# A batch's attention in two places of a group instead of three

### What does this kernel compute?

```python
for t in range(S):
    kt, vt, rt = (k[:, :, t], v[:, :, t], r[:, :, t])
    cur = np.einsum('bhd,bhe->bhde', u[None] * kt, vt)
    y[:, :, t] = np.einsum('bhd,bhde->bhe', rt, state + cur)
    state = w[None, :, :, None] * state + np.einsum('bhd,bhe->bhde', kt, vt)

x = y.transpose(0, 2, 1, 3).reshape(B * S, H * D)     # 3072 x 384
h = x @ w_in                                          # first network
sp = np.where(h > 20.0, h, np.log1p(np.exp(np.minimum(h, 20.0))))
x = (h * np.tanh(sp)) @ w_out
h = np.maximum(x @ w2_in, 0.0)                        # second network
out = (h * h) @ w2_out
```

### What does the change do?

From batch 3 of tile 1 on (`by_batch`, 17 batches; the batches before keep their form), a group has two places. Behind the ups stand the crosses, the outers and the scores of all four units (`batch_first`). Behind the second down stand the values of all four units and the transposes of the batch before. The scores of units 0 and 1 fill a_ps, those of units 2 and 3 fill b_ps; the outer products of all four go to h_ps[0], so TensorE first waits until ScalarE has read the third up's result there, and the first up of the next group waits for the state updates. VectorE masks two units with one instruction of 512 columns; a second buffer for masked scores (at2_sb) lies in a part of x2_sb that is free at that time. ScalarE's rounding of the transposed batch (`round_x`) moves between the second and third `round_g` of a group.

```diff
--- before.py
+++ after.py
@@ -105,6 +105,9 @@
 
         kp_sb = x2_flat[:, (X2SLOTS - 1) * KT * TOK:(X2SLOTS - 1) * KT * TOK + 2 * PAIRS * CHUNK]
         kp_sb = kp_sb.rearrange("p (i a t) -> p i a t", i=2, a=PAIRS)
+
+        at2_sb = x2_flat[:, ((X2SLOTS - 1) * KT + 2) * TOK:((X2SLOTS - 1) * KT + 3) * TOK]
+        at2_sb = at2_sb.rearrange("p (u i t) -> p u i t", u=2, i=2)
 
         room = x2_sb[:, :, :, :].rearrange("p a b c -> p (a b c)")
 
@@ -214,11 +217,26 @@
 
             return not (isinstance(j, int) and UNITS * j + u < UNITS + AHEAD)
 
+        def by_batch(j, u):
+
+            return not (isinstance(j, int) and UNITS * j + u < UNITS + 3 * PAIRS)
+
+        def at_slot(j, u):
+
+            if by_batch(j, u) and u % PAIRS >= 2:
+                return at2_sb[:, u % PAIRS - 2, :, :]
+            return at_sb[:, u % 2, :, :]
+
         def banks(j, u):
 
 
 
             b, p = divmod(u, PAIRS)
+            if by_batch(j, u):
+                both = (a_ps, b_ps)[p // 2]
+                at0 = 2 * CHUNK * (p % 2)
+                return ([both[:, at0 + i * CHUNK:at0 + (i + 1) * CHUNK] for i in range(2)],
+                        h_ps[0][:, 2 * HD * p:2 * HD * (p + 1)], y_ps)
             if padded(j, u):
                 both = (b_ps, a_ps)[u % 2]
                 return ([both[:, i * CHUNK:(i + 1) * CHUNK] for i in range(2)],
@@ -280,7 +298,7 @@
         def turns_early(j, i):
 
             now, passed = batch_at(j, i)
-            return bool(passed) and (now is None or i == 2 or is_start(j) and i == 0)
+            return bool(passed) and is_start(j) and i == 0
 
         block = ctx.enter_context(nc.Block())
 
@@ -585,7 +603,7 @@
                 nc.scalar.activation(t_sb[:, i, :], t_sb[:, i, :], ACT.Sin, scale=2.0,
                                      bias=math.pi / 4).then_inc(sine, 1)
 
-            def mlp1_group(j, i, passed=None, slices=()):
+            def mlp1_group(j, i, passed=None, slices=(), turned=None):
 
                 group = range(GROUP * i, GROUP * (i + 1))
                 for m, f in enumerate(group):
@@ -601,7 +619,9 @@
                 for f in group:
                     sin(j, f)
                 nc.scalar.preload_act_table_set("silu_and_others")
-                for f in group:
+                for m, f in enumerate(group):
+                    if turned and m == 2:
+                        round_x(*turned)
                     round_g(j, f)
 
             def first_groups():
@@ -686,20 +706,16 @@
                 for i in range(1 if is_start(j) else 0, GROUPS - 1):
                     slices = ((12,), (13,), (14,), (15,)) if is_start(j) and i == 1 else ()
                     passed = batch_at(j, i)[1]
-                    mlp1_group(j, i + 1, passed if turns_early(j, i) else None, slices)
-                    if passed and not turns_early(j, i):
-                        round_x(*passed)
+                    mlp1_group(j, i + 1, None, slices, passed)
                 passed = batch_at(j, GROUPS - 1)[1]
                 if last_tile(j):
                     for f in range(GROUP):
                         relu_step(j + 1, f, f > 0)
                 else:
-                    mlp1_group(j + 1, 0)
+                    mlp1_group(j + 1, 0, turned=passed)
                 dst = x2_sb[:, at(0 if last_tile(j) else j), :, :]
                 for c in reversed(range(KT)):
                     copy_out(j, dst, c, ROOT_HALF)
-                if passed:
-                    round_x(*passed)
 
             mlp1_tile(0)
             with act.Fori(1, TILES - 2) as j:
@@ -914,6 +930,18 @@
                 for i in range(2):
                     op = nc.vector.tensor_tensor(at_sb[:, u % 2, i, :], banks(j, u)[0][i], mask[:, :], ALU.mult)
                 op.then_inc(masked, 1)
+
+            def mask_pair(j, u):
+                n = UNITS * j + u
+                dve.wait_ge(unit, n + 2)
+                if isinstance(n, int) and n == UNITS + 3 * PAIRS:
+                    dve.wait_ge(av, n)
+                elif not (isinstance(n, int) and n < UNITS + 4 * PAIRS):
+                    dve.wait_ge(av, n - 2)
+                dst = (at_sb[:, :, :, :], at2_sb)[u % PAIRS // 2].rearrange("p u i t -> p (u i) t")
+                both = (a_ps, b_ps)[u % PAIRS // 2][:, :].rearrange("p (i t) -> p i t", i=4)
+                nc.vector.tensor_tensor(dst, both, mask[:, :].unsqueeze(1).broadcast_to([P, 4, CHUNK]),
+                                        ALU.mult).then_inc(masked, 2)
 
             def update_state(j, u):
                 b, p = divmod(u, PAIRS)
@@ -1077,9 +1105,9 @@
                     if early:
                         rest_x(*passed)
                     if now:
-                        mask_scores(*units[0])
-                        mask_scores(*units[1])
-                        for u in units[0:2]:
+                        mask_pair(*units[0])
+                        mask_pair(*units[2])
+                        for u in units:
                             if keeps_state(*u):
                                 update_state(*u)
                     if following:
@@ -1096,12 +1124,6 @@
                             round_w2(GROUP * (i - 1) + f)
                         else:
                             gated(tile, f)
-                    if now:
-                        mask_scores(*units[2])
-                        mask_scores(*units[3])
-                        for u in units[2:4]:
-                            if keeps_state(*u):
-                                update_state(*u)
                     if following:
                         make_k_hats(*following)
                         diag_sum(*following)
@@ -1247,6 +1269,22 @@
                 for m in (u, u + 1):
                     unit_scores(j, m).then_inc(unit, 1)
 
+            def batch_first(j, b, gates):
+
+                first = PAIRS * b
+                units = range(first, first + PAIRS)
+                pe.wait_ge(hats, BATCH * j + b + PAIRS)
+                pe.wait_ge(x_rest, BATCH * j + b - 1)
+                pe.wait_ge(masked, UNITS * j + first)
+                pe.wait_ge(h_used, gates)
+                for u in units:
+                    unit_cross(j, u)
+                if keeps_state(j, first):
+                    for u in units:
+                        unit_outer(j, u)
+                for u in units:
+                    unit_scores(j, u).then_inc(unit, 1)
+
             def unit_first(j, u):
 
                 unit_ready(j, u)
@@ -1273,7 +1311,7 @@
                 pe.wait_ge(masked, n + 1)
                 for i in range(2):
                     h = 2 * p + i
-                    op = nc.tensor.matmul(y[:, h * HD:(h + 1) * HD], at_sb[:, u % 2, i, :],
+                    op = nc.tensor.matmul(y[:, h * HD:(h + 1) * HD], at_slot(j, u)[:, i, :],
                                           loaded(j, b)[:, VN0 + h * HD:VN0 + (h + 1) * HD],
                                           start=tile0, stop=True, skip_group_check=True)
                 op.then_inc(av, 1)
@@ -1394,6 +1432,10 @@
                     skip = 2 if is_start(j) and i == 0 else 0
                     for m in range(skip, GROUP):
                         f = GROUP * group + m
+                        prior = batch_at(j, i - 1)[0] if i else None if is_start(j) or last else (j + 1, 1)
+                        if m == 0 and prior and by_batch(prior[0], PAIRS * prior[1]) and \
+                                keeps_state(prior[0], PAIRS * prior[1]):
+                            pe.wait_ge(state, 2 * (UNITS * prior[0] + PAIRS * (prior[1] + 1) ))
                         if tile is not j and last:
 
                             pe.wait_ge(w_rest_pool, FT - W1_DVE + f + 1)
@@ -1425,20 +1467,19 @@
                         continue
                     first = PAIRS * now[1] if now else None
                     if now:
-                        pair_first(now[0], first)
+                        if is_start(j) and i == 1:
+                            pe.wait_ge(state, 2 * (UNITS + first))
+                        batch_first(*now, FT * tile + GROUP * group + 3)
                     down_step(j, GROUP * i)
                     down_step(j, GROUP * i + 1)
                     if now:
-                        unit_last(now[0], first)
-                        unit_last(now[0], first + 1)
-                        pair_first(now[0], first + 2)
+                        for u in range(first, first + PAIRS):
+                            unit_last(now[0], u)
+                    if passed:
+                        pe.wait_ge(x_rest, BATCH * passed[0] + passed[1])
+                        transposes(*passed)
                     down_step(j, GROUP * i + 2)
                     down_step(j, GROUP * i + 3)
-                    if now:
-                        unit_last(now[0], first + 2)
-                        unit_last(now[0], first + 3)
-                        if passed and not turns_early(j, i):
```

(1 more changed line is left out.)

### Where does the old version spend its time?

One profiled execution on the slowest core, in us unless ns is written; L12 is line 12 of the kernel. 1 busy time (PEld: TensorE's weight loads), 2 busy tenths in 40 slices (PEclk: granted clock), 3 DMA queues, 4 the chain that ended last, 5 costly groups with the idle time before them and its releaser, 6 DMA issues.

```text
span 945.6 us, 13522 instructions
## 1 busy us (share of the span) xinstructions
PE 936.8 (99%) x4779; PEld 787.5 (83%) x4779; DVE 405.7 (43%) x753; ACT 491.9 (52%) x849; POOL 288.9 (31%) x232
## 2 busy tenths in 40 slices
PE   8999999999999999999999999999999999999998
PEld 6878888888888888888878887888888888888887
DVE  7856755565555555554344632213112113122110
ACT  3387667666666666667787833233233323323322
POOL 6782611111111212220002456333323333233322
PEclk9999999999999999999999999999999999999999
DMA  7442111111111211110201310000000000000000
GB/s 297 181 140 112 51 51 51 51 51 51 50 50 50 75 76 50 50 50 1 101 1 33 101 33 1 1 33 0 0 33 0 0 33 0 34 0 0 34 1 33
DMA packets 9685, 46.29 MB, mean 49 GB/s; under 512 B 1200, under 2 KB 1328, under 8 KB 6704
## 3 DMA queue, kind: packets, MB, share of 16 engines
q1 hardware_dynamic: 9648, 45.82, 13.5%
HBM read 41.09 MB, written 4.72 MB: 48 GB/s over the span
## 4 chain that ended last, share of the span: by engine, by line
PE 91%; DVE 2%; ACT 2%; issue 1%; POOL 1%; DMA 1%; SPq 0%; DVEq 0%; POOLq 0%; ACTq 0%
PE acc L1307 26%; PE h L1294 13%; PE h L1296 13%; PE h L1295 13%; PE acc L1311 13%; PE y_ps L1276 3%; PE y_ps L1231 2%; PE b_ps L1198 2%; PE a_ps L1198 2%; PE h L1146 1%; DVE hidden L947 1%; POOL w_sb L426 1%; PE a_ps L1218 1%; ACT hidden L579 1%; PE b_ps L1167 1%
## 5 line engine op out<-in xcount | busy, mean ns | idle before, releaser
L1307 PE MATMUL acc<-g_sb,w_sb 128*128 128x512 f32 x1152 | 296.6, 392 | 1.2 <-ACT g_sb L553 1.2
L1307 PEld LDWEIGHTS acc<-g_sb,w_sb 128*128 128x128 f32 x1152 | 213.5, 188 | 44.2 <-ACT g_sb L553 1.4
L1294 PE MATMUL h<-x_sb,w_sb 128*128 (+1 forms) x576 | 227.2, 394 | 0.6 <-ACT hidden L573 0.6
L1296 PE MATMUL h<-x_sb,w_sb 128*128 (+1 forms) x576 | 224.4, 390 | 0.0
L1295 PE MATMUL h<-x_sb,w_sb 128*128 (+1 forms) x576 | 224.3, 389 | 0.0
L434 POOL TENSOR_TENSOR g_sb<-hidden,g_sb 128x512 fp32r<-128x512 f32 x96 | 123.5, 1288 | 241.1 <-ACT g_sb L553 241.1
L964 DVE SCALAR_TENSOR_TENSOR hidden<-h,hidden 128x512 f32<-128x512 f32 x96 | 66.4, 692 | 293.3 <-ACT hidden L645 280.0
L645 ACT ACTIVATE hidden<-h 128x512 f32<-128x512 f32 x96 | 57.4, 598 | 252.1 <-PE h L1296 252.1
L1311 PE MATMUL acc<-g_sb,w_sb 128*128 128x512 f32 x576 | 163.2, 391 | 0.3
L553 ACT ACTIVATE g_sb<-hidden 128x512 fp32r<-128x512 f32 x192 | 117.1, 625 | 57.5 <-PE acc L1311 53.1
L1311 PEld LDWEIGHTS acc<-g_sb,w_sb 128*128 128x128 f32 x576 | 107.7, 188 | 24.2 <-POOL g_sb L434 1.8
(11 more groups left out here) (131 smaller groups left out, 874.1 us busy)
## 6 DMA issues: line engine op xcount, KB each, us to landing
ring<-loads SPq DMA_DIRECT2D x21, 1152.0 KB, 5.1
x_sb<-weights SPq DMA_DIRECT2D x16, 384.0 KB, 6.0
ring<-weights SPq DMA_DIRECT2D x16, 384.0 KB, 3.1
out<-x_sb SPq DMA_DIRECT2D x5, 768.0 KB, 3.3
hidden<-loads SPq DMA_DIRECT2D x1, 1152.0 KB, 9.6
x_sb<-loads SPq DMA_DIRECT2D x1, 1152.0 KB, 11.7
out<-ring SPq DMA_DIRECT2D x3, 256.0 KB, 2.0
ring<-loads SPq DMA_DIRECT2D x1, 640.0 KB, 5.5
```

Source lines behind the costliest of these rows:

```text
L1294: nc.tensor.matmul(h_ps[i][:, :], wt[0], xs[0], start=k == 0, stop=False)
L1296: op = nc.tensor.matmul(h_ps[i][:, :], wt[1], xs[0], start=False, stop=k == KT - 1)
L1307: nc.tensor.matmul(acc[c][:, :], w_sb[:, part, f, DM + c * P:DM + (c + 1) * P], g_sb[:, i, 0, :], start=f == 0 and part == 0, stop=False)
```

### How long did it take before?

| | |
|---|---|
| median of three runs | 948.3 us |
| profiled execution, own time | 947.52 us |
| its span | 945.6 us |
| PE matmul busy | 936.8 us (99%) |
| DVE / ACT / POOL busy | 405.7 / 491.9 / 288.9 us |
| granted TensorE clock | 1.0 |
| PE's share of the chain that ended last | 91% |
| down matmuls (L1307 and L1311), busy | 296.6 and 163.2 us |
| up matmuls (L1294, L1295, L1296), busy | 227.2, 224.3, 224.4 us |

### What happened to the run time?

Run time went up by 0.57%.

The changed kernel is slower. Against 947.84 us for the kernel before, it took 954.36 us (median of 8 executions, 950.2 to 969.49); the ratio is 1.0057, with a 95% interval from 1.0039 to 1.0075. The ratios leave out the execution of 969.49 us and are not quotients of the medians. Timed twice more, on a chip with the kernel before beside it, it took 950.90 us (ratio 1.0043, 1.0029 to 1.0056) and 950.68 us (1.0037, 1.0023 to 1.0051). So 3 to 3.5 us are lost every time; the first timing took some 3.5 us more than these two, which is taken up last.

What follows compares the result with a forecast made beforehand. TensorE was taken to bound the kernel; 2.7 to 4.4 us saved over 17 batches plus perhaps 0.4 us from uncut ups, about 3.7 us, gave 944.3 us, range 942.0 to 947.6.

Steps and rivals of the forecast that it cites:

- TensorE bounds the kernel: Where the change acts, TensorE waits once, 0.6 us in 405 us; only changes to its own stream move the end.
- ScalarE's third read: New wait before the crosses; the read ends 0.68 us before the ups end, so it should be met, little to spare.
- Transposes that no longer cut the ups of every third group: In every third group's ups: no longer cut by transposes, they give perhaps 0.4 us more.
- One change between small and large matmuls less: On TensorE, in each of 17 batches: saves 0.16 to 0.26 us a batch, 2.7 to 4.4 us in all.
- coming back to large matmuls: Six downs right behind attention take 1.47 us, undisturbed 1.38: the return costs 0.09 us.
- changing over from the values: Second place's cross, outer and scores take 1.72 us against 1.65 behind the ups: 0.07 us goes in the change-over.
- another 0.1 us for crosses, outers and scores: They change over once a batch, not twice: up to 0.1 us, estimated from the 1.65 us behind the ups.
- The way to a slower kernel: Late wait starts small matmuls 0.4 us late per batch: 6.8 against 3.7 us saved, 951.4 us; slower by over 0.3%: 0.06.
- A few tenths that might be lost: In the first of the new groups ScalarE also splits weights; a few tenths of a us may be lost once.
- The wide masks: On VectorE, off the path: all units' masks due within two down steps, 4.2 us; two wide ones fit easily.

Runs made afterwards that it cites:

- the gap in the start filled: Changed kernel with ten more idle products of 256 columns on TensorE in the start, ahead of unit 4's scores: 950.09 us, ratio 1.0026.

### Why was the prediction wrong?

The prediction was 944.3 us (942.0 to 947.6), faster with a chance of 0.62. Measured were 954.4 us in the first timing and 950.7 to 950.9 us in two later ones, against 947.4 to 947.8 us before: slower, by 3.0 to 3.5 us in the later two.

**Main cause: the late turn of each tile's last batch.** The first up step of a tile's first network needs all four batches of that tile: transposed on TensorE (the turn), rounded by ScalarE, and with the rest that the rounding leaves, which VectorE makes. The last of them is turned in the third group of the tile before, and the first up that needs it comes right behind that group's downs. Before, the transposes stood within that group's ups, and the rest was ready long before the downs ended (trace of the kernel before, the group ahead of tile 5's first up):

```profile
464.18 0.56 DVE L898 TENSOR_TENSOR x_sb<-b_ps,x_sb 128x384 fp32r<-128x384 f32 x1 [3.28 <-ACT x_sb L543]
...
475.08 0.39 PE L1294 MATMUL h<-x_sb,w_sb 128*128 128x512 f32 x1
```

The change moved the transposes behind the second down, and the rounding behind the sines, a table load and two roundings in ScalarE's queue. TensorE then waited 2.0 us at the first up of tile 5 and 0.3 us at that of each of the tiles 2 to 4. With only this undone the kernel took 946.76 us against 950.90 us on the same chip, 4.1 us less; by the traces, the stretch from the first new group on went from 409.31 to 405.50 us, against 406.66 us before. With the late turn of one group (of the five that have one) alone put into the kernel before, that took 950.22 us against 947.44 us.

The waits shown add up to 2.8 us of the 3.8 that the late turn costs by the traces; the rest lies around them. Against the kernel with the turn put back, the two groups on either side of a tile's first up take 2.3 us more at tile 5, 1.3 us at tiles 2 to 4 together and 0.3 us at tile 1. Behind a short wait the first up matmul takes 0.34 us to the next (394.37 to 394.71), in an ordinary group 0.23. The differences of the medians are up to 1.0 us larger than those of the traced stretches (4.1 and 3.8, 3.5 and 2.7, 3.3 and 2.3 us); executions of one kernel on one chip scatter by as much.

Within that, the place in ScalarE's and VectorE's queues makes the long wait. With TensorE's order kept and only those two queues changed in the group ahead of tile 5's first up (the rounding ahead of the sines, the rest ahead of the gated products), the 2.0 us wait vanished and the kernel took 947.64 us; the rounding started at 471.27 us and not at 476.08 us, for transposes that ended within 0.3 us of each other. The Trainium skill, in "TensorE: Matmul & The Clock Gate", section "Architectural detail: the array is 16× 32×32, not 1× 128×128", calls the queues of ScalarE and VectorE strictly first in, first out; by that rule the rounding cannot overtake the sines queued ahead of it although its input is there, and the trace agrees: the transposes were done at 471.4 us, and ScalarE ran four sines, a table load and two roundings before it took them. The short waits are VectorE's part: at tile 4 the rounding had ended at 390.64 us, and the rest ran only from 393.57 to 394.12 us. For these the trace alone speaks; no run moved the rest by itself.

Point by point:

- *TensorE bounds the kernel, and only its own stream moves the end as long as the moved work comes in time.* Right as a sentence, but the condition was looked at only for the masks and for ScalarE's third read, and not for the turned batch. This is the step that failed. The forecast even counted the move as a gain: "Transposes that no longer cut the ups of every third group give perhaps 0.4 us more." A cut does cost that much: with the transposes put back into the ups, each such group took 22.04 us where an ordinary one took 21.92. But the late turn cost 3.8 us (409.31 less 405.50) net of it. The wait for `x_rest` at the first up of a tile stands in the code. In the trace before, the rest in the group without a batch ended at 464.7 us and the up that needs it started at 475.1 us, and ScalarE began its sines at 471.6 and its roundings at 475.1; where the new place in the queues would put it could have been read off.
- *One change between small and large matmuls less saves 0.16 to 0.26 us a batch, 2.7 to 4.4 us over 17.* Far too large: an ordinary group went from 21.94 to 21.92 us, 0.02 us. With the late turn undone, all of the two-place form saved 1.2 us by the traces (406.66 to 405.50), most of it, 0.7 us, in the first two of its groups; the medians say 0.7 us. The 0.09 us for coming back to large matmuls are real: the first up of a group now takes 0.68 us to its fourth matmul, where it took 0.77 behind the transposes. The 0.07 us for "changing over from the values" (the second place took 1.72 us, the first 1.65) were misread: the place behind the ups was not the undisturbed case, but one that starts cheaply, since the first small matmul behind a large one costs less. Eight value instructions behind downs take 0.83 us, the eight behind those 0.89 us; before, eight behind downs took 0.83 us whether crosses or transposes came next, so it is what stands ahead that counts. A place that is removed takes such a cheap entry with it, and 0.06 us of the 0.09 are given back there. The estimate of up to another 0.1 us for crosses, outers and scores was taken from the 1.65 us of a whole place, in which no row sets a change-over apart; the merged place takes 3.38 us where the two took 3.37.
- *The wait for ScalarE's third read is met, 0.68 us early.* Right: it ended 0.68 us ahead in the changed kernel too, and the crosses started without a gap. The way to a slower kernel that was priced from it (small matmuls behind the wait that start 0.4 us late in each batch, 951.4 us) came near the time by luck, for a reason that did not occur. A few tenths that might be lost in the first of the new groups were not: it took 22.87 us, and 23.34 before.
- *The wide masks are off the path.* Right: a mask of 512 columns takes 0.69 us (two of 256 took 0.42 and 0.43), and no value waited in the loop.

**What stays open.** The late turn explains 950.7 to 950.9 us. The 954.4 us of the first timing are 3.5 us more. Its two executions at a mean granted clock of 1.0 took 950.2 and 950.8 us, so what comes on top goes with the lowered clock. The six others had 0.977 to 0.998, and the one that was profiled had half clock from 18 to 62 us, in the start that is the same in both kernels. In two later timings three of eleven executions of the changed kernel had a clock under 1.0, and four of 34 of the kernel before. The 2 us wait did not lower the clock in any of five traces that have it. With the gap in the start filled, two of six executions still had 0.999. Why the first timing fell into it so much more often is open. Whether this part belongs to the change at all was not shown.

### What carries over to other kernels?

When an operation is moved that feeds another engine, follow its product through every queue to the instruction that needs it first, also across the tile's border: here the move was made for 0.02 us a group and missed a deadline that comes once a tile. The border group is the one to check, above all one in which the usual work falls away and so no longer covers the wait. And a change between large and small matmuls is priced by a whole group's period, not by the steps beside it: what one seam costs, the next may give back.

### What did the hardware show that was not expected?

Small matmuls right behind a large one are cheaper than the same ones behind other small ones: eight value instructions take 0.83 us and 0.89 us, four crosses 0.42 and 0.49 us in the kernel before. The trace suggests why: the weights of the first are loaded while the large one still streams. Starts of the weight loads (PEld) in the changed kernel's second trace, in one group:

```profile
358.05 1.09 PEld L1253 LDWEIGHTS y_ps<-st_sb,ring 112*128 112x128 f32 x8
...
365.64 1.09 PEld L1314 LDWEIGHTS y_ps<-ring,at_sb 128*128 128x128 f32 x8
366.65 0.97 PEld L1314 LDWEIGHTS y_ps<-ring,x_sb 128*128 128x128 f32 x8
```

and of the matmuls that use them:

```profile
358.27 1.03 PE L1253 MATMUL y_ps<-st_sb,ring 112*128 112x96 f32 x8
...
365.87 0.99 PE L1314 MATMUL y_ps<-ring,at_sb 128*128 128x48 f32 x8
366.70 1.06 PE L1314 MATMUL y_ps<-ring,x_sb 128*128 128x48 f32 x8
```

Behind a large matmul the load starts 0.22 and 0.23 us ahead of its matmul, in the middle of a run of small ones 0.05 us. The Trainium skill, in "TensorE: Matmul & The Clock Gate", section "Architectural detail: the array is 16× 32×32, not 1× 128×128", says that TensorE's queue can pull a weight load ahead of matmuls in flight; the trace agrees, with 0.22 us for a load behind 512 columns. No run changes this alone, so that it makes the difference of 0.06 us is argued and not shown.

A wait of 2.0 us on TensorE left the granted clock at 1.00 behind it, in every trace that has it; in one execution the granted clock was 0.50 from 18 to 62 us, behind a wait of 1.2 us among small matmuls that ended at 16.0 us. The same wait took 0.8 to 1.0 us in the traces of five other executions, of the kernel before, of the changed one and of altered ones, and the clock stayed at 1.00 there. That the wait brought the clock down is not shown.
